# Routing of a fused attention and expert kernel: GpSimd takes steps of the expert choice, count and ranks run a pass later, tables are spread over more slots

**Trace summary.** The page is one execution under the profiler, slowest core; times in us unless marked ns, Lnnn a source line. Parts: engine busy times, 40 slices in busy tenths (PEclk is TensorE's granted clock), DMA queues, the critical chain, the costliest instruction groups (busy, mean ns, idle before and its releaser), DMA issues. The chain is left out here.

```text
span 1237.5 us, 24446 instructions
## 1 busy us (share of the span) xinstructions
PE 1150.9 (93%) x10176; PEld 985.7 (80%) x10176; DVE 556.2 (45%) x1242; ACT 442.8 (36%) x1038; POOL 361.0 (29%) x283
## 2 busy tenths in 40 slices
PE   2799999999999988999999999959999999999998
PEld 1488887887877876778887778849999899999997
DVE  4688788888888622221111111133343434343332
ACT  1477576766666620111101011013232333233322
POOL 3566575757656615344200000031010100000000
PEclk9999898989989968999999999979999999999999
DMA  6122122333221329999999999520000100000000
GB/s 106 20 41 41 25 53 62 78 72 72 65 68 45 118 78 342 386 358 386 363 328 324 324 337 328 195 83 26 26 27 1 51 1 27 1 26 1 26 1 26
DMA packets 140638, 152.71 MB, mean 123 GB/s; under 512 B 78504, under 2 KB 124272, under 8 KB 140528
## 3 DMA queue, kind: packets, MB, share of 16 engines
q1 hardware_dynamic: 130528, 127.75, 32.8%
q0 software_dynamic: 5536, 17.31, 4.0%
q10 hardware_dynamic: 4464, 6.10, 1.3%
HBM read 129.70 MB, written 21.43 MB: 122 GB/s over the span
## 5 line engine op out<-in xcount | busy, mean ns | idle before, releaser
L1447 PE MATMUL mlp_ps<-xg_t,win 128*128 128x512 f32 x864 | 215.5, 396 | 1.4 <-DVE xg_t L1520 1.4
L1458 PE MATMUL mlp_ps<-wout,sq_hl 128*128 128x384 f32 x1152 | 215.4, 336 | 0.0
L1458 PEld LDWEIGHTS mlp_ps<-wout,sq_hl 128*128 128x128 f32 x1152 | 204.2, 188 | 7.2
L1447 PEld LDWEIGHTS mlp_ps<-xg_t,win 128*128 128x128 f32 x864 | 160.9, 189 | 32.0 <-DVE xg_t L1520 1.8
L1191 PEld LDWEIGHTS expert_ps<-xs_t,w_sb 128*128 128x128 f32 x1488 | 173.8, 195 | 9.1 <-ACT xs_t L1217 1.0
L1191 PE MATMUL expert_ps<-xs_t,w_sb 128*128 128x128 f32 x1488 | 174.0, 278 | 0.6 <-ACT xs_t L1217 0.6
L1201 PE MATMUL expert_ps<-w_sb,ht_sb 128*128 128x384 f32 x496 | 168.0, 492 | 5.6 <-DVE ht_sb L1250 3.9
L1201 PEld LDWEIGHTS expert_ps<-w_sb,ht_sb 128*128 128x128 f32 x496 | 92.8, 192 | 64.9 <-DVE ht_sb L1250 4.9
L1527 DVE TENSOR_TENSOR sq<-relu 128x512 f32<-128x512 f32 x96 | 66.5, 692 | 160.1 <-ACT relu L1485 158.8
L748 DVE TENSOR_TENSOR p_cur<-newt,cst 128x256 f16<-128x256 f32 x288 | 108.9, 419 | 50.2 <-PE newt L394 47.4
L1422 POOL DMA_INDIRECT gathered<-sorted_y,back x24 | 25.6, 1065 | 344.2 <-POOLq L1567 201.8
(11 more groups left out here) (193 smaller groups left out, 1622.4 us busy)
## 6 DMA issues: line engine op xcount, KB each, us to landing
w_sb<-in_moe_w SPq DMA_DIRECT2D x62, 1536.0 KB, 8.1
xs<-sorted_x SPq DMA_DIRECT2D x31, 192.0 KB
sorted_y<-ys ACTq DMA_DIRECT2D x31, 192.0 KB, 6.4
k_raw<-in_k SPq DMA_DIRECT2D x24, 192.0 KB, 2.9
q_pad<-in_q SPq DMA_DIRECT2D x24, 192.0 KB, 3.9
v_raw<-in_v SPq DMA_DIRECT2D x24, 192.0 KB, 4.0
out<-o_sb SPq DMA_DIRECT2D x6, 768.0 KB, 3.5
sorted_x<-zeros SPq DMA_DIRECT2D x11, 384.0 KB, 5.3
```

The source lines that it names most:

```text
L1447: mm = pe.matmul(ps[:, 4 + f % 2, :], win[:, a, kd, f * P:(f + 1) * P], xg_t[:, par, b, kd], start=(kd == 0 and a + b == 0), stop=(kd == K ...
L1458: mm = pe.matmul(ps[:, t, 0:DM], sq_hl[:, f % RING, a, t * P:(t + 1) * P], wout[:, b, f], start=(f == 0 and a + b == 0), stop=(f == K2 - 1 ...
```

**Timings so far.**

| | us |
|---|---|
| median of the three runs shown | 1234.64 (1233.22 to 1236.0) |
| the profiled execution | 1239.32 |
| its span, first to last instruction | 1237.5 |
| busy: PE / DVE / ACT / POOL | 1150.9 / 556.2 / 442.8 / 361.0 |
| attention, up to the experts' first product | 457.1 |
| experts, 31 tiles | to 806.3 |
| dense | to 1237.5 |

**Computes.**

```python
for t in range(S):                                   # attention
    y[:, :, t] = einsum('bhd,bhde->bhe', q[:, :, t], state)
    v_old = einsum('bhde,bhd->bhe', state, kt)
    state = state + bt * einsum('bhd,bhe->bhde', kt, vt - v_old)
# x: 3072 tokens x 384
logits = xn @ en.T / tau                             # 8 experts
expert_idx = argmax(logits, axis=1)
h = maximum(x[mask] @ w1[e], 0); out[mask] = gate_w[mask] * (h @ w2[e])   # for each expert e
# dense: 384 -> 2048 -> 384
h = maximum(x @ w_in, 0); out = (h * h @ w_out)
```

**Change tried.**

- `choose` is split. The two reductions stay on VectorE (`lead`, step 0 in pass n+2 behind store_products 2, step 1 in pass n+3 behind newton_p 3). The other steps go to GpSimd in pass n+3: subtraction, comparison with 0 and product behind `low_a`, then subtraction and comparison behind `low_part`. Each waits for the one before.
- `count` moves from pass n+3 to the start of pass n+4. `rank` loses its copy: steps 0 and 1 read the counts in PSUM, and stand behind the transpose of pass n+4. The product with `hot` (`pick_rank`) goes to GpSimd in pass n+5, behind `low_a`; the reduction and the cast to `place` stand in VectorE's pass n+5 behind newton_p 2 and newton_p 3.
- TensorE's first `products` of the pass with the count waits for the advanced `base` (the copy's wait is gone).
- `early_table` has 11 steps instead of 13, over passes 20, 21 and 22 instead of 19 and 20. The three steps that make `taken` go to the experts' block.
- `scatter` comes one pass later; the last one stands behind the loop.
- In the experts' block the last chunk's choice and rank are split between the engines in the same way; the late table is made behind tiles 1 (`late_rows`) and 2 (`late_table`) instead of tile 0, logits, gates and places behind tiles 3, 5 and 6 instead of 2, 4 and 5.

```diff
+        def choose(n, step):
+
+            if n % B != B - 1 or not 0 <= n < NP - B:
+                return
+            rt.choose(pool, cs, cst, logits, n // B, step)
+
+        def pick_rank(n):
+
+            if n % B != B - 1 or not 0 <= n < NP - B:
+                return
+            rt.pick_rank(pool, n // B)
...
             half_a(n)
             first_tt(n)
             low_a(n)
+            choose(n - 3, 0)
+            choose(n - 3, 1)
+            choose(n - 3, 2)
+            pick_rank(n - 5)
             difference(n - 1)
             low_part(n - 1)
-            scatter(n - 7)
+            choose(n - 3, 3)
+            choose(n - 3, 4)
+            scatter(n - 8)
+        scatter(NP - B - 1)
...
             pe.wait_ge(s_t3, 4 * n + p + 1)
-            if p == 2 and n % B == B - 1 and B <= n < NP:
-                pe.wait_ge(rt.s_copied, n // B)
+            if p == 1 and n % B == 0 and 2 * B <= n:
+                pe.wait_ge(rt.s_base, n // B)
...
             turn(n + 1, 1)
+            count(n - 4)
             new_outputs(n - 2, 1)
             solve(n - 1)
...
             turn(n + 1, 2)
-            count(n - 3)
             newton_t(n, 2)
...
             first_rhs(n - 1)
             first_t(n)
+            rank(n - 4, 0)
+            rank(n - 4, 1)
+            early_table(n - 5, 0)
+            early_table(n - 5, 1)
+            early_table(n - 6, 5)
+            early_table(n - 6, 6)
+            early_table(n - 7, 9)
+            early_table(n - 7, 10)
             newton_p(n, 1)
+            early_table(n - 5, 2)
             store_products(n + 1, 1)
-            early_table(n - 4, 0)
-            early_table(n - 5, 6)
+            early_table(n - 5, 3)
+            early_table(n - 6, 7)
             residual(n - 1)
+            early_table(n - 5, 4)
+            early_table(n - 6, 8)
             newton_p(n, 2)
-            early_table(n - 4, 1)
-            early_table(n - 5, 7)
+            rank(n - 5, 2)
             norm_k(n + 2)
-            rank(n - 3, 0)
             newton_p(n, 3)
-            early_table(n - 4, 2)
-            early_table(n - 5, 8)
-            rank(n - 3, 1)
+            lead(n - 3, 1)
+            rank(n - 5, 3)
             store_products(n + 1, 2)
-            choose(n - 2, 0)
-            rank(n - 3, 2)
+            lead(n - 2, 0)
             newton_p(n, 4)
-            early_table(n - 4, 3)
-            early_table(n - 5, 9)
-            choose(n - 2, 1)
-            rank(n - 3, 3)
             new_values(n - 1)
             store_products(n + 1, 3)
-            early_table(n - 4, 4)
-            early_table(n - 5, 10)
-            choose(n - 2, 2)
-            rank(n - 3, 4)
             newton_p(n, 5)
-            early_table(n - 4, 5)
-            early_table(n - 5, 11)
-            choose(n - 2, 3)
-            rank(n - 3, 5)
             new_state(n - 1)
             sum_k(n + 3)
-            choose(n - 2, 4)
-            early_table(n - 5, 12)
             newton_p(n, 6)
...
+    def lead(self, dve, logits, c, step):
+
+        if step == 0:
+            dve.tensor_reduce(self.tok[:, 0], logits[:, c * self.B:(c + 1) * self.B, :], AX.X, ALU.max)\
+               .then_inc(self.s_top, 1)
+        else:
+            dve.wait_ge(self.s_fall, c + 1)
+            dve.tensor_reduce(self.tok[:, 1], self.pair[:, 0], AX.X, ALU.max).then_inc(self.s_lead, 1)
+
+    def choose(self, pool, cs, cst, logits, c, step):
 
         B, E = self.B, self.E
-        lg = logits[:, c * B:(c + 1) * B, :]
+        chosen = slice(c * B, (c + 1) * B)
         if step == 0:
-            dve.tensor_reduce(self.tok[:, 0], lg, AX.X, ALU.max).then_inc(self.s_pick, 1)
-            return
-        dve.wait_ge(self.s_pick, 4 * c + step)
-        if step == 1:
-            dve.tensor_tensor(self.pair[:, 0], lg, self.over_experts(self.tok[:, 0]), ALU.is_ge)\
-               .then_inc(self.s_pick, 1)
+            pool.wait_ge(self.s_top, c + 1)
+            pool.tensor_tensor(self.pair[:, 0], logits[:, chosen, :], self.over_experts(self.tok[:, 0]), ALU.subtract)\
+                .then_inc(self.s_pick, 1)
+        elif step == 1:
+            pool.wait_ge(self.s_pick, 3 * c + 1)
+            pool.tensor_scalar(self.pair[:, 1], self.pair[:, 0], 0.0, None, ALU.is_ge).then_inc(self.s_pick, 1)
         elif step == 2:
+            pool.wait_ge(self.s_pick, 3 * c + 2)
             fall = cst[:, cs.FALL:cs.FALL + E].unsqueeze(1).to_broadcast([P, B, E])
-            dve.tensor_tensor(self.pair[:, 1], self.pair[:, 0], fall, ALU.mult).then_inc(self.s_pick, 1)
+            pool.tensor_tensor(self.pair[:, 0], self.pair[:, 1], fall, ALU.mult).then_inc(self.s_fall, 1)
         elif step == 3:
-            dve.tensor_reduce(self.tok[:, 1], self.pair[:, 1], AX.X, ALU.max).then_inc(self.s_pick, 1)
+            pool.wait_ge(self.s_lead, c + 1)
+            pool.tensor_tensor(self.pair[:, 1], self.pair[:, 0], self.over_experts(self.tok[:, 1]), ALU.subtract)\
+                .then_inc(self.s_pick, 1)
         else:
-            dve.tensor_tensor(self.hot[:, c * B:(c + 1) * B], self.pair[:, 1], self.over_experts(self.tok[:, 1]), ALU.is_equal)\
-               .then_inc(self.s_hot, 1)
+            pool.wait_ge(self.s_pick, 3 * c + 3)
+            pool.tensor_scalar(self.hot[:, chosen], self.pair[:, 1], 0.0, None, ALU.is_ge).then_inc(self.s_hot, 1)
...
             dve.wait_ge(self.s_counted, c + 1)
-            wait(dve, self.s_base, c + 1)
-            dve.tensor_copy(self.counted[:, :], counted).then_inc(self.s_copied, 1)
+            dve.wait_ge(self.s_base, c + 1)
+            wait(dve, self.s_at, c)
+            dve.tensor_tensor(self.at[:, 0], counted[:, 0:B * E].rearrange("p (t e) -> p t e", e=E),
+                              self.base[:, :].unsqueeze(1).to_broadcast([P, B, E]), ALU.add).then_inc(self.s_rank, 1)
         elif step == 1:
-            dve.wait_ge(self.s_copied, c + 1)
-            dve.wait_ge(self.s_base, c + 1)
-            dve.tensor_tensor(self.at[:, 0], self.counted[:, 0:B * E].rearrange("p (t e) -> p t e", e=E),
-                              self.base[:, :].unsqueeze(1).to_broadcast([P, B, E]), ALU.add).then_inc(self.s_rank, 1)
+            dve.wait_ge(self.s_rank, 2 * c + 1)
+            dve.tensor_tensor(self.base[:, :], self.base[:, :], counted[:, B * E:(B + 1) * E], ALU.add)\
+               .then_inc(self.s_base, 1)
         elif step == 2:
-            dve.wait_ge(self.s_rank, 3 * c + 1)
-            dve.tensor_tensor(self.base[:, :], self.base[:, :], self.counted[:, B * E:(B + 1) * E], ALU.add)\
-               .then_inc(self.s_base, 1)
-        elif step == 3:
-            dve.wait_ge(self.s_hot, c + 1)
-            dve.wait_ge(self.s_rank, 3 * c + 1)
-            dve.tensor_tensor(self.at[:, 1], self.at[:, 0], self.hot[:, c * B:(c + 1) * B], ALU.mult).then_inc(self.s_rank, 1)
-        elif step == 4:
-            dve.wait_ge(self.s_rank, 3 * c + 2)
+            dve.wait_ge(self.s_at, c + 1)
             dve.tensor_reduce(self.place_f[:, c * B:(c + 1) * B], self.at[:, 1], AX.X, ALU.add).then_inc(self.s_rank, 1)
         else:
-            dve.wait_ge(self.s_rank, 3 * c + 3)
-            dve.tensor_copy(self.place[:, c * B:(c + 1) * B], self.place_f[:, c * B:(c + 1) * B]).then_inc(self.s_place, 1)
+            dve.wait_ge(self.s_rank, 2 * c + 2)
+            dve.tensor_copy(self.place[:, c * B:(c + 1) * B], self.place_f[:, c * B:(c + 1) * B])\
+               .then_inc(self.s_place, 1)
+
+    def pick_rank(self, pool, c):
+
+        pool.wait_ge(self.s_hot, c + 1)
+        pool.wait_ge(self.s_rank, 2 * c + 1)
+        pool.tensor_tensor(self.at[:, 1], self.at[:, 0], self.hot[:, c * self.B:(c + 1) * self.B], ALU.mult)\
+            .then_inc(self.s_at, 1)
...
-            ins = dve.tensor_tensor(before, incl, full, ALU.subtract)
-        elif step == 11:
-            ins = dve.tensor_scalar(left, before, -1.0, float(NS1), ALU.mult, ALU.add)
-        elif step == 12:
-            ins = dve.scalar_tensor_tensor(out=self.taken[:, :], in0=left, scalar=0.0, in1=full,
-                                           op0=ALU.max, op1=ALU.min)
+            return
...
+        for part in range(2):
+            rt.lead(dve, logits, LAST, part)
         for j in range(NS):
             half(j)
             if j == 0:
                 for part in range(rt.RANK):
                     rt.rank(dve, count_ps[:, 0:rt.CW], LAST, part)
                 ends()
+            if j == 1:
+                late_rows()
+            if j == 2:
                 late_table()
-            if j == 2:
+            if j == 3:
                 shift_logits()
-            if j == 4:
+            if j == 5:
                 gates()
-            if j == 5:
+            if j == 6:
                 places_back()
             keep_y(j)
```

49 lines of the change are left out of this document (29 added, 20 removed).

**Forecast.** TensorE was taken as busy nearly all the time, attention passes 5 to 22 holding 30.8 us of excess from stalls and clock falls. 30.8 - 13.25 left = 17.5 saved, 1234.64 to 1217.1 us; range 1207.5 to 1228.

**Outcome.**

| | before | changed |
|---|---|---|
| median (lowest to highest), us | 1235.32 (1233.22 to 1239.04) | 1216.7 (1212.72 to 1217.62) |
| profiled execution / its span | 1239.32 / 1237.5 | 1216.07 / 1214.3 |
| attention, up to the experts' first product | 457.10 | 432.79 |

The account below looks back on a forecast made before the run.

Parts of the forecast that it names:

- Part 1: Attention, choice moved to GpSimd: steps of 0.28 us fit the slack, and each choice pass keeps 0.35 us of excess.
- Rival D: Small GpSimd steps are dear: from 0.81 us a step the gain is gone, at 0.98 the total is 1238.9; chance 0.08.
- Part 2: Count and first ranks at the next pass's start: PSUM operands are not held up; waiting for base costs 0.1 us.
- rival C: The new wait on s_base bites, ranks come out behind newton_p 1, clock falls: +9.7 us, 1226.9; chance 0.13.
- Part 3: Rank product on GpSimd, cast a pass later stalls behind resid_hl: 0.6 us plus 0.95 for falls; pass keeps 1.55.
- the chance of a fall behind such a stretch: Probability that TensorE's granted clock falls behind an idle stretch of 0.93 to 0.99 us, taken as 0.7.
- Part 4: Early tables in passes 20 to 22: held-up steps and falls leave 3.6, 1.85 and 1.25 us.
- Part 5: Transfers and experts: later first-tile load and scatters hidden, tables in tiles 1 to 6 covered by TensorE; 0 us.
- Rival B: Experts' second-tile stall, 19.48 in place of 10.85 us, dissolves in the new order: 8.6 us go, 1208.5; chance 0.1.
- The leftover: Excess remaining after the change in the attention passes, summed over the terms: 13.25 us.
- all 30.8: Excess of attention passes 5 to 22 over 15.48 us each, read from the profiled execution before: 30.8 us.
- becomes 1234.64 - 17.5: Step subtracting the 17.5 us saving, read from the profiled execution, from the median shown, giving 1217.1 us.

Follow-up runs that it names:

- twice_the_steps: Changed kernel with three more GpSimd operations of 32 columns behind the choice's first three steps and two behind its last two, without a reader: 1219.97 us.
- choice_on_vector: Changed kernel with all five steps of the choice back on VectorE, count, ranks and tables as changed: 1228.36 us.
- cast_early: Changed kernel with the cast of place moved ahead of newton_p 3: 1212.07 us.
- cast_every_pass: Changed kernel with an extra SBUF-to-SBUF cast of 4 columns, read by nobody, behind newton_p 3 in fourteen more passes: 1226.66 us.
- tails_spread: Changed kernel with the eight zero transfers issued two behind each of the first four dense pieces, not in a row: 1206.24 us.
- tails_one_at_a_time: Changed kernel with the eight zero transfers in their old place, each issued when the one before has landed: 1206.18 us.
- before, again: The kernel before, unedited, profiled a second time: 1236.96 us, ratio 1.0001.
- both: Changed kernel with the cast of place ahead of newton_p 3 and the zero transfers two at a time behind the dense pieces: 1203.02 us.
- experiment 7: Changed kernel with the eight zero transfers spread, two behind each of the first four dense pieces: 1206.24 us, ratio 0.9749.
- experiment 4: Changed kernel with only the choice's five steps back on VectorE: 1228.36 us, ratio 0.9935.
- experiment 6: Changed kernel with count and ranks in mid-pass again, on VectorE from an SBUF copy, a pass later than before; choice stays on GpSimd: 1215.85 us.
- ranks_in_mid_pass: Changed kernel with count and all rank steps back in mid-pass on VectorE, choice on GpSimd: 1215.85 us, ratio 0.9833.

**Why the prediction was right, and where it was not.**

**Part 1, the choice: right in kind and size.** Choice passes were to keep 0.35 and kept 0.03 to 0.14. The step was put at 0.13 + 0.14 = 0.28 and came every 0.33 to 0.37 (0.24 to 0.29 for the operation, some 0.08 of gap). The straight line through 384 and 1024 columns thus gave an operation about half as long as it was, and the pause between two dependent ones too long. `d` ended at 198.42, 0.11 ahead of the residual at 198.53, and `tt_cur` at 210.63, 0.12 ahead of the transpose at 210.75: both slacks held, by a tenth, and twice_the_steps overruns the first. Rival D needed 0.81 a step. The factor of two that the Trainium skill (GPSIMD Engine Reference, 4.1 Engine selection) gives for GpSimd on two inputs would have made 0.36 of VectorE's 0.18; the trace has 0.24 to 0.29. The move pays although each step is slower there: the last step alone took 1.88 us on VectorE beside `tt_cur`, where such a step undisturbed takes 0.17 to 0.19 (choice_on_vector).

**Part 2, the ranks: half the size.** 0.1 forecast, 0.21 measured, and the wait on `base` (rival C, with +9.7) did not bite: base was advanced at 212.26, before newton_p 1 at 212.60. The reason given, that an operation with a PSUM operand isn't held up, is shown by the 0.15 and 0.16 beside `a_l`.

**Part 3, the cast: right to the hundredth, wrong on the clock.** 0.73, 0.95 and +0.54 (0.6 forecast) came as read from the table cast. The step that failed is the chance of a fall behind such a stretch: 0.7, from five in seven of one execution. In this place it was 12 in 46 over this study, about 0.26. Seven events of one profile were a poor sample, and the second execution of the same code had two of seven. All falls together were 6.1 us of the forecast (2.8 here, 3.3 in passes 20 to 22); the trace after has one fall, 1.46. Two readings in that step were also off, without weight: one of the seven stretches was 1.00, and the fall read there lasted 3.4 us at the lower clock (0.58 over 4.00), not 3.9.

**Part 4, the tables: oversized by 5.6.** 6.7 forecast, 1.1 measured. 3.3 of the 5.6 are falls again, of which passes 20 to 22 had none. For the rest, the steps are held up as said (0.36, 0.69), but I charged each to the path. Only pass 20 shows a loss (1.00), about half of which is its cast of place: cast_early, which takes that away, has 0.45 left there. Passes 21 and 22 show none. That VectorE had room which I had denied it in the stretch before newton_p 2 is argued from this; no run moves the table steps alone.

**Part 5: right.** The load of the first tile is hidden, the tables in tiles 1 to 6 too (tiles of 10.84), and the second tile's stall remained. Rival B had 0.1; its 8.6 us did exist and were to be had, by an edit that the change did not make.

**Why the total came out all the same.** It is luck in part: errors of opposite sign met. The leftover was put at 13.25 and was 5.49: 7.8 too high, of which 4.6 are falls. Against it stand three things. The profiled execution of before carried 3.8 more than the second one, most of it in falls, and my sum took all 30.8 from the median, though the median did not hold these: 1239.32 is 4.0 above 1235.32. The step that failed is "becomes 1234.64 - 17.5". Then pass 5 starts 1.26 later (116.94 against 115.68), behind a fall of the clock in the first passes:

```profile
56.00:60.00 4.00, 3.83 (x66) 3.08 (x64) 3.16 (x10) 1.76 (x5) 1.49 (x2) 0.64 0.75 132
```

That is the view by stretches after; before has 1.00 there. Of the eleven kernels with the change or a variant of it, seven show such a fall in passes 0 and 1. Three more (cast_every_pass, tails_spread, tails_one_at_a_time) have no fall there: a group of four small products takes 0.40 us in place of 0.28 for longer, up to 52 to 58 us, where before has them at 0.28 from 45.75 on. In these ten pass 5 starts at 116.67 to 117.28. In twice_the_steps, with the same code up to there, it starts at 115.41, as in both executions of before (115.68 and 115.45). So the loss is not tied to the code alone; I did not foresee it, and its cause was not tested. And what lies behind the experts' first product took 781.5 in place of 780.4. That is the dense stage: from its first product to the end 420.77 us in place of 419.23, less 0.4 gained ahead of it. The stage starts at the lower clock and comes back to the upper one 7.9 us after its first product before, 11.1 after (timelines of TensorE, then views by stretches; before, then after):

```profile
818.27 1.97 PE L1437 MATMUL mlp_ps<-cst,xg 128*128 128x128 f32 x8 [11.96 <-DVE xg L1515]
824.00:828.00 4.00, 4.00 (x15) 3.17 (x14) 0.38 (x1) 0.60 (x1) 3.02 (x4) 0.73 0.35 98
...
793.53 1.97 PE L1473 MATMUL mlp_ps<-cst,xg 128*128 128x128 f32 x8 [12.01 <-DVE xg L1551]
804.00:808.00 4.00, 4.00 (x18) 3.29 (x17) 1.70 (x4) 1.98 (x4) 0.19 (x1) 0.92 0.28 83
```

The other executions that I compared follow the same order: back after 8.0 us, stage 419.43 (before, again); 8.6 and 419.52 (tails_spread); 9.6 and 420.0 (both); 11.2 and 420.97 (cast_early). So this 1.1, and the 1.2 of experiment 7, are the time at which the clock came back; what sets that time is open.

So 25.3 - 1.26 - 1.1 + 0.3 (pass 23) = 23.2 between the two profiled executions, and 18.6 between the medians, which lie 4.0 below and 0.6 above them.

**Where the 18.6 come from.** The excess before is 27 in the execution nearer to the median, after 5.5, so 21.5. The choice, put back last, is 11.7 (experiment 4). The ranks' place, put back last, is about 1 (experiment 6). Tables and last choice (passes 19 to 22) go from 67.42 to 63.25, 4.2. Some 4.6 are left, and they belong to the passes behind the choice (14.55 before, again; 5.4 in choice_on_vector, where the choice is back but the ranks are not), where three disturbances met: the fall left by `hot`, the rank steps and a second idle stretch. So the shares depend on the order: with the ranks still in mid-pass the choice is worth about 27.0 - 4.2 - 6.1 = 16.7 (an estimate from the excess of before, again and of ranks_in_mid_pass, 6.1), with the ranks moved 11.7. The 4.6 go when either disturbance leaves these passes. That they come from falls and from delays that added up is argued, not shown.

**What to carry to other kernels.**

When a small operation on VectorE takes the time of a GpSimd operation beside it, look first at what its successor releases: moving it by one place (the cast, 3.6 us in the passes) or to GpSimd itself (the choice, 11.7 us) is worth it where TensorE waits behind it. Two changes that relieve the same passes share their gain: taking back one at a time shows less than both gave. A share of events with a chance in them, such as falls of the clock, has to be counted over several executions, and a saving read from one profiled execution is to be subtracted from that execution's time, not from a median that lacks its bad luck. Don't issue eight or twelve indirect transfers in a row where other engines have work with no slack; two or four in a row did no harm here.

**What the runs showed of the hardware.**

- Small GpSimd operations: 32 columns take 0.23 to 0.25 us with two inputs and 0.29 to 0.31 with a constant; 384 take 0.84 to 0.92. Dependent ones stand 0.33 to 0.37 apart.
- VectorE's reduction of 32 columns (0.18) and sum with one PSUM operand (0.15) run undisturbed beside a GpSimd operation; with two SBUF operands (0.76) or as a cast (0.73) they wait for its end. The cast 0.76 us earlier took 0.12.
- TensorE's granted clock fell to its 1.2 GHz level behind 12 of 46 idle stretches of 0.95 us in one place, behind 7 of 14 of 0.90 to 1.00 in the kernel before, 2 of 4 of 1.11 and 1.12, and 9 of 9 of 1.36 to 1.41; a fall behind a short one costs 1.46 us. Which of the short ones changes from execution to execution.
- Twelve indirect transfers of GpSimd in a row, 1.27 us apart, held waits of VectorE and ScalarE, and with them SyncE's next load, until 2.28 us after the last; eight, until 1.60 to 1.65 after it; four in a row or one at a time, none.
- After the 12 us in which TensorE stands ahead of the dense stage, the granted clock came back 7.9 to 11.2 us after the stage's first product, from one execution to another (six compared), and the stage took 419.2 to 421.0 us with it.
